# A fused mLSTM and mixture kernel: zero-padded operands, a longer warm-up and a shared gate split in its first stage

## What was changed

The operands of the first stage get zero rows: keys and queries use 64 rows of each half instead of 40, and the split gate rows and the head selector use 128 instead of 48. The buffers are zeroed whole at the start, one by VectorE and three by GpSimd. The warm-up is 16 matmuls of a zero tile instead of 6, and waits for that tile alone. Six DMAs (three copies of each gate) load the gate rows, and the output-gate loads wait for them. Of the gate splitting, VectorE keeps the first column range; in the others ScalarE makes the two bfloat16 cuts and GpSimd the two remainders, and the late chains are issued a tile earlier.

```diff
-WARM_UP = 6
+WARM_UP = 16
...
-        zero_b = sb("zero_b", [P, BLK + 1], BF16)
+        zero_b = sb("zero_b", [P, P], BF16)
...
-        sel = sb("sel", [3 * BH, BH], BF16)
+        sel = sb("sel", [P, BH], BF16)
...
-        selx = tok_reg("selx", [GR, BH * P], BF16)
+        selx = tok_reg("selx", [P, BH * P], BF16)
...
-        gc_parts = tok_reg("gc_parts", [GR, 2, S], BF16)
+        gc_parts = tok_reg("gc_parts", [P, 2, S], BF16)
...
-        GATES_LATE = {1: 2, 4: 3}
+        CHAIN_AT = {0: 2, 2: 3}
+        FIRST_CUT = {1: 2, 3: 3}
+        SECOND_CUT = {2: 2, 4: 3}
...
-            sp.dma_start(fgs[:, :], fg.unsqueeze(0).to_broadcast([3, BH, S])).then_inc(gates_in, 16)
-            sp.dma_start(brel[:, :], ig.unsqueeze(0).to_broadcast([3, BH, S])).then_inc(gates_in, 16)
+            for k_ in range(3):
+                sp.dma_start(fgs[BH * k_:BH * (k_ + 1), :], fg).then_inc(gates_in, 16)
+                sp.dma_start(brel[BH * k_:BH * (k_ + 1), :], ig).then_inc(gates_in, 16)
...
+            nc.gpsimd.memset(gc_parts[:, :, :], 0.0).then_inc(parts_zero, 1)
+            for r in range(1, RA):
+                nc.gpsimd.memset(kq[r][:, :, :, :], 0.0).then_inc(rows_zero, 1)
...
+            def gate_left(part):
+                cols = slice(*GATE_PARTS[part])
+                pool.wait_ge(cut_ok, 2 * part - 1)
+                nc.gpsimd.tensor_tensor(gc_left[:, :, cols], gc[:, :, cols], gc_cut[:, :, cols], ALU.add).then_inc(left_ok, 1)
+
+            def gate_parts(part):
+                cols = slice(*GATE_PARTS[part])
+                pool.wait_ge(cut_ok, 2 * part)
+                nc.gpsimd.tensor_tensor(gc_parts[0:GR, :, cols], gc_left[:, :, cols], gc_cut[:, :, cols], ALU.add)\
+                    .then_inc(parts_ok, 1)
...
-            for r in OG_ORDER[:OG_EARLY]:
-                og_load(r)
             act.wait_ge(dstep, 1)
             nc.scalar.activation(warm[:, 0:1], warm[:, 1:2], ACT.Sigmoid)
+            act.wait_ge(gates_in, 96)
+            for r in OG_ORDER[:OG_EARLY]:
+                og_load(r)
...
+            def cut(part, again):
+                cols = slice(*GATE_PARTS[part])
+                if again:
+                    act.wait_ge(left_ok, part)
+                    src, block_ = gc_left, block2
+                else:
+                    act.wait_ge(rows_ok, part + 1)
+                    src, block_ = gc, block1
+                nc.scalar.activation(gc_cut[:, :, cols], src[:, :, cols], ACT.Copy, scale=block_[:, :]).then_inc(cut_ok, 1)
...
-            for r in range(RA):
-                nc.vector.memset(kq[r][HALF // 2:HALF, 1, :, :], 0.0).then_inc(rows_zero, 1)
+            nc.vector.memset(kq[0][:, :, :, :], 0.0).then_inc(first_zero, 1)
...
-                        h, rows = PAIRS * half + a, slice(HALF * half, HALF * half + HD)
+                        h, rows = PAIRS * half + a, slice(HALF * half, HALF * (half + 1))
...
-                            rows = slice(HALF * half, HALF * half + HD)
+                            rows = slice(HALF * half, HALF * (half + 1))
...
-                        pe.wait_ge(consts, NCONST)
+                        pe.wait_ge(zero_ok, 1)
                         for _ in range(WARM_UP):
-                            nc.tensor.matmul(slots["B7"][0:BLK + 1, :], zero_b[:, :],
-                                             ident_b[:, :].unsqueeze(1).to_broadcast([P, 4, P]), start=True, stop=True)
+                            nc.tensor.matmul(slots["B7"][:, :], zero_b[:, :],
+                                             zero_b[:, :].unsqueeze(1).to_broadcast([P, 4, P]), start=True, stop=True)
+                        pe.wait_ge(consts, NCONST - 1)
```

More of the change, by code:

```diff
@@ L428, in mlstm_moe_mixer @@
         rows_zero = sem("rows_zero")
+        first_zero = sem("first_zero")
+        zero_ok = sem("zero_ok")
+        parts_zero = sem("parts_zero")
         pads_zero = sem("pads_zero")
         vprep = sem("vprep")
+        rows_ok = sem("rows_ok")
+        cut_ok = sem("cut_ok")
+        left_ok = sem("left_ok")
         parts_ok = sem("parts_ok")
@@ L534, in load_qk @@
                 n = seq[t]
-                if t < RA:
-                    sp.wait_ge(rows_zero, t + 1)
+                if t == 0:
+                    sp.wait_ge(first_zero, 1)
+                elif t < RA:
+                    sp.wait_ge(rows_zero, t)
                 else:
@@ L592, in piece_lo @@
                 pool.wait_ge(w_lo_ok, j + 1)
+            nc.gpsimd.memset(zero_b[:, :], 0.0).then_inc(zero_ok, 1)
             nc.gpsimd.memset(sel[:, :], 0.0).then_inc(sel_ok, 1)
@@ L600, in _ @@
             nc.gpsimd.memset(causal_b[:, :], 0.0).then_inc(vprep, 1)
-            nc.gpsimd.memset(zero_b[:, :], 0.0).then_inc(vprep, 1)
-            pool.wait_ge(vprep, 3)
+            pool.wait_ge(vprep, 2)
             nc.gpsimd.affine_select(out=ident[:, :], in_=ident[:, :], compare_op=ALU.not_equal, fill=1.0, base=0,
@@ L614, in _ @@
                 nc.gpsimd.memset(z[:, PAIRS * HD1:CW], 0.0).then_inc(pads_zero, 1)
+            def gate_left(part):
[7 more added lines that the diff above has]
+                    .then_inc(parts_ok, 1)
+            gate_left(1)
+            gate_parts(1)
             for t in range(NT):
@@ L624, in _ @@
                     after_pe(pool, ("cell", t - 2))
-                    nc.gpsimd.tensor_tensor(qg[t % 2][0:BLK, :, :], kq[t % RA][0:BLK, 1, :, :], eg[t % 2][0:BLK, :, :],
-                                            ALU.mult).then_inc(qg_ok, 1)
+                    nc.gpsimd.tensor_tensor(qg[t % 2][:, :, :], kq[t % RA][:, 1, :, :], eg[t % 2][:, :, :], ALU.mult).then_inc(qg_ok, 1)
+                if t in SECOND_CUT:
+                    gate_left(SECOND_CUT[t])
                 if B <= t < NS:
@@ L633, in _ @@
                         .then_inc(decayed, 1)
+                if t in SECOND_CUT:
+                    gate_parts(SECOND_CUT[t])
                 if t in first_at:
@@ L661, in sigmoids @@
                     nc.scalar.activation(sig[:, part, :], sig[:, part, :], ACT.Sigmoid).then_inc(sig_ok, 1)
+            act.wait_ge(dstep, 1)
+            nc.scalar.activation(warm[:, 0:1], warm[:, 1:2], ACT.Sigmoid)
+            act.wait_ge(gates_in, 96)
             for r in OG_ORDER[:OG_EARLY]:
                 og_load(r)
-            act.wait_ge(dstep, 1)
-            nc.scalar.activation(warm[:, 0:1], warm[:, 1:2], ACT.Sigmoid)
             act.wait_ge(sel_ok, 4)
@@ L671, in _ @@
                                      sel[:, heads].rearrange("p (h a) -> p a h", h=2).unsqueeze(3)
-                                     .to_broadcast([GR, PAIRS, 2, P]), ACT.Copy).then_inc(selx_ok, 1)
+                                     .to_broadcast([P, PAIRS, 2, P]), ACT.Copy).then_inc(selx_ok, 1)
             sigmoids(OG_ORDER[:OG_EARLY])
@@ L736, in v_evac @@
                 nc.scalar.activation(logit[:, n, :], ps[:, E * EH:E * EH + E], ACT.Copy).then_inc(free(key), 1)
+            def cut(part, again):
[7 more added lines that the diff above has]
+                nc.scalar.activation(gc_cut[:, :, cols], src[:, :, cols], ACT.Copy, scale=block_[:, :]).then_inc(cut_ok, 1)
             decay(0)
+            cut(1, False)
             for t in range(NT + 3):
@@ L745, in _ @@
                     decay(t + 1)
+                if t == 0:
+                    cut(1, True)
+                if t in SECOND_CUT:
+                    cut(SECOND_CUT[t], True)
                 if B <= t + 1 < NT:
                     query_decay(t + 1)
+                if t in FIRST_CUT:
+                    cut(FIRST_CUT[t], False)
                 if t == SIG_AT:
@@ L882, in link, with gate_chain @@
                 dve.wait_ge(dstep, d_count[0])
-            def gate_chain(lo, hi):
+            def gate_chain(part, lo, hi):
                 first = max(lo, 1)
@@ L903, in gate_chain @@
                 link()
-                chained(nc.vector.tensor_tensor(gc[:, 1, lo:hi], brel[:, lo:hi], gc[:, 0, lo:hi], ALU.subtract))
-                link()
+                nc.vector.tensor_tensor(gc[:, 1, lo:hi], brel[:, lo:hi], gc[:, 0, lo:hi], ALU.subtract)\
+                    .then_inc(rows_ok, 1)
+                dve.wait_ge(rows_ok, part + 1)
+                if lo:
+                    return
                 both, left, cut = gc[:, :, lo:hi], gc_left[:, :, lo:hi], gc_cut[:, :, lo:hi]
@@ L912, in gate_chain @@
                 link()
-                nc.vector.scalar_tensor_tensor(gc_parts[:, :, lo:hi], cut, block2[:, :], left, ALU.mult, ALU.add)\
+                dve.wait_ge(parts_zero, 1)
+                nc.vector.scalar_tensor_tensor(gc_parts[0:GR, :, lo:hi], cut, block2[:, :], left, ALU.mult, ALU.add)\
                     .then_inc(parts_ok, 1)
-            dve.wait_ge(gates_in, 32)
-            gate_chain(*GATE_PARTS[0])
-            gate_chain(*GATE_PARTS[1])
+            dve.wait_ge(gates_in, 96)
+            gate_chain(0, *GATE_PARTS[0])
+            gate_chain(1, *GATE_PARTS[1])
             def numerators(t):
```

(4 more changed lines are left out.)

## The program it belongs to

```python
def _attn_ref(q, k, v, i_gate, f_gate, o_gate):        # 2 batches, 8 heads, 768 steps, head size 40
    ...
    for t in range(S):
        kt, vt, qt = (k[:, :, t], v[:, :, t], q[:, :, t])
        m_new = np.maximum(f_gate[:, :, t] + m, i_gate[:, :, t])
        f_stab = np.exp(f_gate[:, :, t] + m - m_new)
        i_stab = np.exp(i_gate[:, :, t] - m_new)
        m = m_new
        C = f_stab[:, :, None, None] * C + i_stab[:, :, None, None] * np.einsum('bhd,bhe->bhde', vt, kt)
        n = f_stab[:, :, None] * n + i_stab[:, :, None] * kt
        h_tilde = np.einsum('bhde,bhe->bhd', C, qt)
        nq = np.einsum('bhd,bhd->bh', n, qt)[:, :, None]
        denom = np.maximum(np.abs(nq), 1.0)
        o = 1.0 / (1.0 + np.exp(-o_gate[:, :, t]))
        y[:, :, t] = o * h_tilde / denom
    return y
...
x = _moe_ref(x=attn_out as (2, 768, 320))    # four attention experts with top-2 gates
return _moe2_ref(x=x)                        # token mixing, then channel mixing, with residuals
```

## Where the time went without the edit

| | |
|---|---|
| time, median of 3 runs | 436.54 us (433.72 to 436.8) |
| the profiled execution | 438.04 us, span 436.3 us, mean granted clock 0.871 |
| TensorE busy, matmuls | 383.4 us (88%) |
| VectorE busy | 210.5 us (48%) |
| ScalarE busy | 164.4 us (38%) |
| GpSimd busy | 68.2 us (16%) |

### Profiler output for the unedited kernel

The page is one execution under the profiler, slowest core; times in us unless marked ns, Lnnn a source line. Parts: engine busy times, 40 slices in busy tenths (PEclk is TensorE's granted clock), DMA queues, the critical chain, the costliest instruction groups (busy, mean ns, idle before and its releaser), DMA issues. The chain is left out here.

```text
span 436.3 us, 7419 instructions
## 1 busy us (share of the span) xinstructions
PE 383.4 (88%) x2870; PEld 332.4 (76%) x2870; DVE 210.5 (48%) x454; ACT 164.4 (38%) x370; POOL 68.2 (16%) x80
## 2 busy tenths in 40 slices
PE   2694887888889788999999859889999999999996
PEld 1383665666768677988888658788899999999996
DVE  2867266524244569686877874436211131223222
ACT  5043423232324457785767464334211111111110
POOL 3022251615230001130003433300000000000000
PEclk9575556655659999999999889999999999999999
DMA  7831232323000314141031331100000010001001
GB/s 209 256 98 48 60 98 62 98 62 92 0 2 2 87 58 108 38 111 38 0 74 44 105 90 42 50 2 2 1 2 0 2 60 2 0 0 62 0 2 60
DMA packets 11976, 23.17 MB, mean 53 GB/s; under 512 B 1414, under 2 KB 8326, under 8 KB 11942
## 3 DMA queue, kind: packets, MB, share of 16 engines
q1 hardware_dynamic: 10742, 19.22, 15.8%
q10 hardware_dynamic: 864, 1.97, 1.4%
q0 software_dynamic: 336, 1.51, 1.2%
HBM read 17.59 MB, written 1.97 MB: 45 GB/s over the span
## 5 line engine op out<-in xcount | busy, mean ns | idle before, releaser
L1502 PE MATMUL psS<-w_ch_hi,rT_lo 128*128 128x320 f32 x144 | 44.5, 309 | 0.0
L1502 PE MATMUL psS<-w_ch_lo,rT_hi 128*128 128x320 f32 x144 | 44.5, 309 | 0.0
L1502 PE MATMUL psS<-w_ch_hi,rT_hi 128*128 128x320 f32 x144 | 44.3, 308 | 0.0
L1206 DVE SCALAR_TENSOR_TENSOR rT_lo<-psB,rT_hi 128x512 fp32r<-128x512 f32 x18 | 12.4, 691 | 48.9 <-ACT rT_hi L855 48.9
L769 ACT ACTIVATE pr<-psS,negmax 128x768 f32<-128x768 f32 (+5 forms) x48 | 30.0, 637 | 14.7 <-issue 12.4
L1206 DVE SCALAR_TENSOR_TENSOR rT_lo<-psBcell,rT_hi 128x512 fp32r<-128x512 f32 x18 | 12.4, 691 | 47.3 <-ACT rT_hi L855 47.3
L855 ACT ACTIVATE rT_hi<-psBcell 128x512 fp32r<-128x512 f32 x18 | 10.8, 599 | 52.1 <-PE psBcell L1217 52.1
L1217 PE MATMUL psS<-ks,qs 128*128 128x512 f32 (+3 forms) x128 | 30.1, 362 | 0.0
L855 ACT ACTIVATE rT_hi<-psB 128x512 fp32r<-128x512 f32 x18 | 10.8, 599 | 50.5 <-PE psB L1217 50.5
L1076 DVE TENSOR_REDUCE negmax<-psS 128x1 f32<-128x768 f32 (+5 forms) x48 | 27.5, 614 | 4.2 <-PE psS L1397 4.2
L1502 PEld LDWEIGHTS psS<-w_ch_hi,rT_hi 128*128 128x128 f32 x144 | 27.0, 188 | 1.3
(11 more groups left out here) (297 smaller groups left out, 955.9 us busy)
## 6 DMA issues: line engine op xcount, KB each, us to landing
kq<-in_k_q SPq DMA_DIRECT2D x24, 160.0 KB
ks<-ks SPq DMA_DIRECT2D x8, 384.0 KB, 5.0
vone<-in_v SPq DMA_DIRECT2D x12, 164.0 KB
sig<-in_og ACTq DMA_DIRECT2D x6, 320.0 KB, 9.4
knat<-in_kn SPq DMA_DIRECT2D x12, 160.0 KB
raw<-in_w_ch SPq DMA_DIRECT2D x6, 320.0 KB, 3.0
out_x<-fin SPq DMA_DIRECT2D x12, 160.0 KB, 1.9
raw<-in_w_tok SPq DMA_DIRECT2D x4, 384.0 KB, 4.4
```

What stands on the lines that cost most here:

```text
L1206: nc.vector.scalar_tensor_tensor(rT[t % RR][1][:, :], ps[:, :], 0.0, as_f32(rT[t % RR][0][:, :]), ALU.max, ALU.subtract).then_inc(free(key ...
L1502: last = nc.tensor.matmul(ps[:, 512 * (a % 2):512 * (a % 2) + D], lw, rw, start=(m == 0 and j == 0), stop=(m == CM - 1 and j == 2))
```

## Expected

The prediction took TensorE at its lower clock to set the pace of the first stage, some 135 us. Its sum was 436.5 - 22 - 3 - 6 + 1, about 406 us, range 391 to 428.

## Measured

Change in run time: -5.9%.

The changed kernel takes 411.32 us (median of 4 runs, 408.23 to 411.37) against 436.67 us for the kernel before (4 runs, 433.72 to 438.18): a ratio of 0.941, 95% interval 0.934 to 0.948, 25 us less. The profiled execution has a span of 409.6 us and a mean granted clock of 0.962.

The account below looks back on a forecast made before the run.

Parts of the forecast that it names:

- the tile period: First stage: one tile's 11.14 us at the lower clock becomes about 7.5 us at full clock, 3.6 us less per tile.
- the largest term, the clock: First stage: TensorE's clock stays up in a bit more than half of it, saving 20 to 25 us.
- three gains: Savings summed as 22 us from the clock, 3 us from earlier gate loads and 6 us from late chains.
- the strongest way for the forecast to be wrong: First stage: clock stays at 0.50 despite zero rows, split gates and zeroed buffers arrive later; about 441 us, slower at 0.05.
- The late gate chains: Late chains hold TensorE, 6.50 us in one place; moving splitting to other engines returns 5 to 7 us over both.
- The gate rows loaded first: First gate chain waits 6.18 us for its rows; loading them before output gates, in smaller pieces, saves 3 us.
- the estimate of 1 us for the added zeroing and hand-overs: Zeroing on GpSimd and hand-overs between three engines add about 1 us on the path.

## Review

### Why the prediction was right, and where a term was wrong

The prediction was 406 us, 391 to 428, most likely faster; 411.3 us was measured. Direction and mechanism held. The steps that failed are the tile period that the largest term, the clock, was worked out from, and the adding of three gains as if none touched another.

**The main cause is the clock, and the depth of the operands sets it.** In the stretch from 40 to 100 us the granted clock rose from 0.56 to 0.86. With the matmuls reading only the rows that hold data again, and all else as changed, it fell back to 0.59 and the kernel took 428.2 us, 0.988 of the time before instead of 0.941: 17 us by the medians, 20 us by the ratios. With the zero rows alone the kernel took 421.3 us, a ratio of 0.971, at the same clock of 0.86. The gate rows' depth alone gave 0.72 and a ratio of 0.972. At one level of the clock the depth does not change a matmul's time: sixteen `scores` matmuls took 1.16 or 2.08 us with 40 rows as with 64. So the strongest way for the forecast to be wrong, that rows of zeros do not matter to the clock, is refuted. The Trainium skill, "TensorE: Matmul & The Clock Gate", Part 1, says that a hardware monitor sets this clock by how busy TensorE has lately been. The busy share of the profile does not show it in this case: in that stretch the kernel before was busy 51.62 of 60 us at 0.56, the changed one 40.58 of 60 us at 0.86.

These clocks are of one profiled execution each, and the profile's record of the clock does not always agree with the durations: with the zero rows alone it reads 1.00 from 14 to 19 us, while the sixteen `scores` matmuls at 16.80 us took 2.08 us, the time of the lower level. For the stage as a whole the durations bear the record out: of its twelve `scores` steps one ran at the full level in the kernel before and seven in the changed one. The mean clock of a whole execution says little on its time: the kernel before took 432.3 us at a mean of 0.933 and 431.9 us at 0.889.

**The mis-sized term: 20 to 25 us from the clock.** It measured 17 us (medians) to 20 us (ratios) with the other parts in place, and 12 us when the zero rows were added alone. The prediction scaled a tile of 11.14 us to about 7.5 us at full clock and kept only the wait of 1.22 us, for a bit more than half of the stage. The clock stayed up longer than that (0.86 as a mean of 0.50 and 1.00 is 72% of that stretch at the full level), and yet the mean of nine periods fell only from 10.80 to 8.96 us. The faster TensorE ran into a wait that the lower clock had hidden: with zero rows undone it waits 14.0 us for the normalising over the stage, with them 26.7 us. In four of the tiles GpSimd waits, in program order, for ScalarE's copy of a piece of the next stage's weights, and forms the piece's low part by a subtraction, before it masks a decay; VectorE waits 4.66 us for the mask in one such tile and TensorE 5.77 us for VectorE (5.54, 5.77, 4.46 and 2.31 us in the four). With these four subtractions taken out, and so part of the next stage's products left out, the kernel took 396.1 us (a ratio of 0.914), the waits of the stage fell to 15.6 us, and the period to 6.46 us from 48 us on. The wait could be read beforehand: in the tile of before that the prediction scaled, VectorE's product of scores and decay stands idle for 4.36 us behind GpSimd's mask. It cost little there, because TensorE still had work of its own and waited only 1.22 us. The estimate of 7.5 us was wrong the other way too: the product does not come into the open at all, because the kernel's order puts the next tile's scores between a tile's scores and its use of the product, and 6.46 us is the period once GpSimd's wait is gone. That the total came out within 5 us is in part luck: the clock stayed up longer than thought and the full-clock period could be shorter, and against both stood a wait that the prediction did not have.

**The late gate chains: predicted 5 to 7 us.** Right in kind and a little low. With VectorE splitting all gate rows again, and the late chains one and two tiles later again, the kernel took 419.6 us, a ratio of 0.968 against 0.941, the intervals apart: 8 us by the medians, 12 us by the ratios. The wait behind the first late chain is then 6.51 us; in the changed kernel VectorE is done with that chain ahead of the first tile that uses an old state, and TensorE does not wait there. Sharing and earlier issue were not tried apart.

**The gate rows loaded first: predicted 3 us.** Not settled by the times: with the loads as before, 413.1 us, a ratio of 0.954 (0.947 to 0.960) against 0.941 (0.934 to 0.948). That is 2 us by the medians and 5.5 us by the ratios, on both sides of the prediction. The traces show why it is less than the start that was gained: the first scan moved by 5.35 us, the first tile that uses an old state by 1.8 us and the last by 3.3 us; in the changed kernel the first exponential on ScalarE stands behind output gates that arrive later.

**The sum.** The prediction added 22, 3 and 6 us and took 1 us off: 30 us, where 25 us were measured. Undone one at a time, the three parts give back 17, 2 and 8 us by the medians, 27 us, and 20, 5.5 and 12 us by the ratios, some 38 us of a gain of 25: they overlap, and what each gives depends on the others. One way they touch is in the trace: behind the wait of 6.51 us for a late chain the next four gate matmuls took 0.61 us, the time of the lower level, and not 0.39 us. What the longer warm-up did was not tried. In the profile of the changed kernel the first gate matmuls, after 2.1 us without work, soon ran at 0.50 again; in the one with the depths undone they still ran at full clock. That part stays open, as does the estimate of 1 us for the added zeroing and hand-overs.

### What to carry to other kernels

Where TensorE is busy and yet at its lower clock, look at how many rows its operands fill, and try zero rows: here they gave 12 us by themselves, with more waits than before. When one engine is about to become twice as fast, read the idle times of the others, not only their durations: a wait of 4.36 us that cost little before was the next limit. Check the granted clock against the durations of equal matmuls. Work for a later stage, put in program order between the steps of this one, can cost the wait for its inputs besides its own length: in the tile shown, a subtraction of 1.83 us stood in a delay of 6.06 us.

### What the runs showed of the hardware that was not expected

Clock and busy share went opposite ways: over the same 60 us the clock was 0.56 at 51.62 us busy in the kernel before, and 0.86 at 39.23 us busy with the zero rows alone added to it.

Two of VectorE's operations took longer while GpSimd worked. Two pairs of the same operation and shape in the timeline of the changed kernel:

```profile
17.45 0.74 DVE L934 TENSOR_TENSOR_SCAN m_run<-fgs,m_run,brel 48x256 f32<-48x256 f32 x1
...
29.39 2.81 DVE L934 TENSOR_TENSOR_SCAN m_run<-fgs,m_run,brel 48x256 f32<-48x256 f32 x1
...
65.45 1.81 DVE L987 TENSOR_TENSOR vw<-vone,dec 128x328 f32<-128x328 f32 x1
...
73.03 0.49 DVE L987 TENSOR_TENSOR vw<-vone,dec 128x328 f32<-128x328 f32 x1
```

The scan took 2.81 us instead of 0.74 us while GpSimd masked, scaled queries and decayed a state from 29.07 to 32.45 us; the product took 1.81 us instead of 0.49 us while GpSimd decayed a state and masked from 65.39 to 66.90 us. The Trainium skill, "GPSIMD Engine Reference", section 1, says that GpSimd shares its SBUF interfaces with VectorE and contends with instructions of two SBUF inputs; both of these have such inputs, and the trace agrees, by a factor of 3.7 to 3.8. The product of scores and decay, with one of its inputs in PSUM, took 1.22 us at 64.31 us beside GpSimd's work and 1.23 us at 71.89 us without it. The splitting that went to GpSimd was not free for VectorE either: beside one of its remainders (45.93 us) the product that takes 0.49 us took 1.47 us.
